# Unread matrix products of the first phase gathered in one run, and an earlier split of layer 1's last weights

### What does this kernel compute?

```python
def _attn_ref(q, k, v, beta):            # (4, 8, 768, 48), a delta rule over 768 times
    k_n = k / (np.linalg.norm(k, axis=-1, keepdims=True) + 1e-06)
    state = np.zeros((B, H, D, D), dtype=np.float32)
    for t in range(S):
        kt, vt, bt = (k_n[:, :, t], v[:, :, t], beta[:, :, t, None])
        y[:, :, t] = np.einsum('bhd,bhde->bhe', q[:, :, t], state)
        v_old = np.einsum('bhde,bhd->bhe', state, kt)
        state = state + bt[:, :, :, None] * np.einsum('bhd,bhe->bhde', kt, vt - v_old)

def _moe_ref(x, w_in, w_out):            # (3072, 384) by (384, 2048) by (2048, 384)
    h = x @ w_in
    g = np.where(h >= 1, h, np.where(h <= -1, 0.0, (h + 1) ** 2 / 4))
    return g @ w_out

def _moe2_ref(x, w_in, w_out):
    r = np.maximum(x @ w_in, 0.0)
    return (r * r) @ w_out
# result: _moe2_ref(_moe_ref(attention, reshaped to (3072, 384)))
```

### Which lines change?

Seven `keep_busy` calls that stood between the items of the first phase are taken out. Behind the last gram matrix the small unread products go from 18 to 28 (each is two instructions in the trace), the calls tied to steps of the inverse from four of three 128-column blocks to two of four, and one call of four blocks behind them is gone. Three waits that the removed calls held stand in front of the small products. In layer 1, both halves of the split of the last weight group move to the front of their step: on ScalarE ahead of the copies of a solution (`solved`), on VectorE ahead of `clamp`.

```diff
-        SPACED = 18
-        BUSY_AT = (20, 23, 26, 29)
+        SPACED = 28
+        BUSY_AT = (24, 27)
...
                 if f == 1 and t:
                     drain(0, t - 1)
+                if split_at(n) and split_at(n)[1] == NG - 1:
+                    split_weights(*split_at(n))
                 k = solve_at(t, f)
...
-                if split_at(n):
+                if split_at(n) and split_at(n)[1] < NG - 1:
                     split_weights(*split_at(n))
...
             keys_by_queries(0)
             keys_by_queries(1)
-            keep_busy(2 * P, spare_ps)
             keys_by_queries(2)
-            keep_busy(2 * P, spare_ps)
             gram_of(B)
-            keep_busy(2 * P, spare_ps)
             keys_by_queries(B - 1)
-            keep_busy(2 * P, spare_ps)
             for m in range(B + 1, 2 * B):
                 gram_of(m)
-                keep_busy(2 * P, spare_ps)
+            pe.wait_ge(mask_ready, 2)
+            pe.wait_ge(eye_ready, 2)
+            pe.wait_ge(gram_ready, 2)
             for _ in range(SPACED):
                 pe.matmul(spare_ps[0:BLK, 0:BLK], eye[:, 0:BLK], later[:, 0:BLK], start=True, stop=True)
             for j in BUSY_AT:
                 pe.wait_ge(inv_chain, inv_count(j))
-                keep_busy(3 * P, spare_ps)
+                keep_busy(4 * P, spare_ps)
             pe.wait_ge(inv_chain, CH)
-            keep_busy(4 * P, spare_ps)
             keep_busy(3 * P, spare_ps)
             for part in range(HALVES):
                 first_solve(0, part)
...
             def first_step(n):
                 t, f = divmod(n, NF)
+                if split_at(n) and split_at(n)[1] == NG - 1:
+                    split_weights(*split_at(n))
                 if n >= CROWDED:
                     clamp(n)
-                if split_at(n):
+                if split_at(n) and split_at(n)[1] < NG - 1:
                     split_weights(*split_at(n))
```

### Where does the old version spend its time?

One profiled execution on the slowest core, in us unless ns is written; L12 is line 12 of the kernel. 1 busy time (PEld: TensorE's weight loads), 2 busy tenths in 40 slices (PEclk: granted clock), 3 DMA queues, 4 the chain that ended last, 5 costly groups with the idle time before them and its releaser, 6 DMA issues.

```text
span 989.3 us, 23866 instructions
## 1 busy us (share of the span) xinstructions
PE 975.0 (99%) x9996; PEld 789.0 (80%) x9996; DVE 601.7 (61%) x1480; ACT 407.6 (41%) x690; POOL 41.2 (4%) x58
## 2 busy tenths in 40 slices
PE   8999999999999999999999999999999999999998
PEld 7678778777877787787778888888888888888887
DVE  7689878887878797879646773433434334333332
ACT  6467544343434344343435553332333233333332
POOL 6710000000000000000000000000000000000000
PEclk9999999999999999999999999999999999999999
DMA  8431232013101301110004511001010010000000
GB/s 276 134 98 48 68 93 80 17 34 94 44 26 34 95 34 34 35 52 26 2 13 134 181 37 65 1 13 52 1 64 1 1 64 1 32 1 1 32 1 32
DMA packets 28842, 50.72 MB, mean 51 GB/s; under 512 B 2368, under 2 KB 17728, under 8 KB 28736
## 3 DMA queue, kind: packets, MB, share of 16 engines
q1 hardware_dynamic: 28736, 49.19, 15.3%
HBM read 39.75 MB, written 9.44 MB: 50 GB/s over the span
## 4 chain that ended last, share of the span: by engine, by line
PE 94%; DVE 3%; ACT 2%; issue 1%; DMA 0%; DVEq 0%; ACTq 0%
PE psum L1345 39%; PE psum L1321 38%; PE psum L1071 3%; PE psum L1241 2%; PE psum L1157 2%; PE psum L1096 2%; PE psum L1224 1%; PE psum L1208 1%; PE psum L1215 1%; PE psum L1044 1%; PE psum L1022 1%; DVE act_g L1650 1%; DVE tmp L1502 1%; PE psum L1172 1%; PE psum L1041 1%
## 5 line engine op out<-in xcount | busy, mean ns | idle before, releaser
L1321 PE MATMUL psum<-x_hi,w 128*128 128x512 f32 x1152 | 390.3, 394 | 0.8 <-issue 0.8
L1345 PE MATMUL psum<-g_hi,w 128*128 128x512 f32 x1152 | 389.7, 393 | 0.0
L1321 PEld LDWEIGHTS psum<-x_hi,w 128*128 128x128 f32 x1152 | 216.1, 188 | 49.0 <-issue 1.2
L1345 PEld LDWEIGHTS psum<-g_hi,w 128*128 128x128 f32 x1152 | 216.1, 188 | 48.5 <-issue 2.0
L1656 DVE TENSOR_TENSOR g_lo<-act_g,g_hi 128x512 fp32r<-128x512 f32 x192 | 132.3, 689 | 173.6 <-ACT g_hi L899 173.5
L1345 PE MATMUL psum<-g_lo,w 128*128 128x512 f32 x576 | 224.3, 389 | 0.0
L1321 PE MATMUL psum<-x_lo,w 128*128 128x512 f32 x576 | 224.0, 389 | 0.0
L899 ACT ACTIVATE g_hi<-act_g 128x512 fp32r<-128x512 f32 x192 | 121.3, 632 | 244.4 <-PE psum L1345 185.4
L1650 DVE TENSOR_TENSOR act_g<-act_g 128x512 f32<-128x512 f32 x96 | 66.4, 692 | 112.6 <-ACT act_g L892 112.6
L1345 PEld LDWEIGHTS psum<-g_lo,w 128*128 128x128 f32 x576 | 108.2, 188 | 21.3
L1321 PEld LDWEIGHTS psum<-x_lo,w 128*128 128x128 f32 x576 | 108.2, 188 | 21.2
(11 more groups left out here) (145 smaller groups left out, 642.0 us busy)
## 6 DMA issues: line engine op xcount, KB each, us to landing
kt_sb<-in_k_t SPq DMA_DIRECT2D x24, 256.0 KB, 4.0
qt_sb<-in_q_t SPq DMA_DIRECT2D x23, 256.0 KB, 3.5
ring<-in_v_s SPq DMA_DIRECT2D x24, 192.0 KB, 2.8
between_layers<-y_out SPq DMA_DIRECT2D x6, 768.0 KB, 4.3
x_sb<-between_layers SPq DMA_DIRECT2D x6, 768.0 KB, 5.5
result<-y_out SPq DMA_DIRECT2D x5, 768.0 KB, 3.9
gram_or_states<-in_k_s SPq DMA_DIRECT2D x15, 192.0 KB, 2.5
wi_st<-in_w_in SPq DMA_DIRECT2D x7, 384.0 KB, 3.7
```

The lines of the kernel that those rows point to most:

```text
L1321: ins = pe.matmul(h_ps[n % 2][:, :], w_in_part(layer, f // GW, part)[:, kt, fs], x[:, kt, :], start=(at == 0), stop=(at == len(terms) - 1))
L1345: ins = pe.matmul(acc[kt][:, :], w_out_part(layer, f // GW, part)[:, f % GW, ds], g[n % 2][:, :], start=(f == 0 and j == 0), stop=(f == NF ...
```

### How long did it take before?

| | before |
|---|---|
| median of 3 runs | 990.17 us |
| lowest, highest | 989.78, 992.71 us |
| profiled execution: time, span | 990.97 us, 989.3 us |
| TensorE (PE) busy | 975.0 us, 99% |
| VectorE (DVE) busy | 601.7 us, 61% |
| ScalarE (ACT) busy | 407.6 us, 41% |
| GpSimd (POOL) busy | 41.2 us, 4% |
| chain that ended last | PE 94%, DVE 3%, ACT 2%, issue 1% |

### What did the forecast say?

The prediction took TensorE's own queue as the limit where the change first acts: 6.8 us gained ahead of the first solution plus 0.4 us from the split, about 7.2 us, giving 983.0 us, range 981.5 to 988.5.

### What happened to the run time?

| | before | after |
|---|---|---|
| median of 20 runs | 990.5 us | 987.95 us |
| lowest, highest | 989.13, 992.71 us | 984.91, 991.95 us |
| profiled execution: time, span | 990.97, 989.3 us | 987.94, 986.2 us |
| PE busy | 975.0 us | 967.5 us |

A forecast was written before the change was run, and what follows sets the result against it.

The forecast's parts named there:

- TensorE's queue bounds the first phase: First phase: TensorE's own queue is the limit; without seven unread products the first solution starts at 38.1 us, 6.8 us gained.
- the last gram product: First phase, following ScalarE's order with its durations: this product comes at 30.2 to 32.2 us once the spacers are gone.
- the small products: Behind the last gram product: 20 small instructions added to 36 that took 2.06 us, 1.1 us more; 3.2 us in the sum.
- the dense blocks: Behind the small instructions, ahead of the first solution: 19 blocks become 11 and take 2.7 us, 2.0 us less.
- All that stands behind the first solution moves along with it: From the first solution through the first tile: all hangs on that start and should move along with the 6.8 us gained.
- strongest way to slower: First phase: TensorE's clock may rise late without dense products, some 8 us lost, 995 us; slower was given 0.08.
- The split of the last weights: First tile: splitting ahead of the copies removes waits of 1.48 and 0.82 us; 0.4 us counted, as a clamp is delayed.

### Why the forecast of 983.0 us missed, at 987.95 us

The forecast was faster by 7.2 us, 6.8 us of it ahead of the first solution; the kernel became faster by 2.6 us (ratio 0.9973, 0.9961 to 0.9984). The time lies near the slow end of the stated range, 981.5 to 988.5 us, but most of the gain is missing. The main cause: a block of TensorE's own code came 3.75 us late behind bulk loads, and TensorE stood for 2.29 us and then ran at half its clock for 6.8 us.

**TensorE's queue bounds the first phase: right.** Taking out seven unread products of 1.15 us and shortening the run behind the items moved the first solution's start from 45.01 to 37.73 us, 7.28 us where 6.8 us were forecast (the forecast's own 45.01 - 38.1 gives 6.9 us). The single terms held too: the last gram product ran from 30.06 to 32.15 us (forecast 30.2 to 32.2), the small products took 3.0 us (3.2), the dense blocks 2.6 us (2.7).

**All that stands behind the first solution moves along with it: wrong, and this is the step that failed.** From the first solution to layer 1's first product TensorE took 21.88 us instead of 17.26 us, and of 7.28 us only 2.66 us reached that product. The main cause is a block of TensorE's own code that came late. In the traces this code comes in packets of 16 KB, which the profile counts to the same 16 DMA engines as the data. At one place in TensorE's queue the next block is fetched; before, TensorE got there at 47.66 us, when the DMA engines were idle, and the block came at once. The loads that stand around it do not move with TensorE: seven of them, 1.8 MB, start when VectorE has turned the inverse, at 36.9 us before and after the change. TensorE now gets to that place at 40.37 us, with 1.22 MB of them still to start, and the block comes at 44.12 us. By then TensorE had run out of code: it stood for 2.29 us in the middle of a group of products. Two runs show it from both sides. With the seven loads moved behind the first chunk's outputs, the changed kernel had no pause, took 17.29 us from the first solution to layer 1, and took 983.58 us in all (ratio 0.9931, 0.9916 to 0.9946), 0.6 us above the forecast. With nothing changed in the kernel before but the start of those loads, so that they met the block, TensorE stood for 2.28 us in the same group of products and the time rose to 994.61 us (ratio 1.0031, 1.0006 to 1.0057; single runs from 986.68 to 998.21 us). Moved behind the outputs in the kernel before, where they had met no block, the loads change nothing (990.98 us, ratio 1.0002). With only four of the seven early, the changed kernel had no pause either (984.3 us); nearly all of the four had started when TensorE got to the place.

The Trainium skill, page "Runtime: NRT & Kernel Launch", section "Instruction fetch mechanics", says that the sequencer fetches code in 16 KiB blocks through a DMA queue of its own, and that crossing a block's boundary is mostly hidden. The trace agrees on the size (80 packets of 16,384 bytes); on the hiding the measurement decides: hidden before, 2.29 us in the open after.

**The clock: the right danger, at the wrong place.** The forecast's strongest way to slower was that TensorE's clock would rise late without the dense products among the items. It rose earlier than before (34.9 us against 41.2 us in the records of the granted clock). But it fell to 1.2 GHz at 48.6 us, behind the pause, until 55.4 us, and a group of 32 small products took 0.80 us instead of 0.48 us. The lead shrank from 4.77 us at the pause's end to 2.66 us, so about 2.1 us went to the clock, beside 2.5 us for the pause. That a pause is enough was shown by itself: with the loads out of the way and a wait of 2.8 us put in by hand, the clock fell for 13.7 us and the kernel took 991.84 us instead of 983.58 us (7.9 us more by the ratios to the kernel before). The Trainium skill, page "TensorE: Matmul & The Clock Gate", section "HAM oscillation — how this bites in real kernels", tells of waits for DMA that put the engine back at the lower level; the traces here agree, at 0.50 to 0.51 of full speed behind the two pauses for code, and show the same behind one for GpSimd.

**The split of the last weights: right in size, with another reason for what is lost.** VectorE's wait of 1.48 us and TensorE's idle time of 0.82 us are gone, step 14's first product gained 1.0 us, and about half of it was left at step 16 (2.64 us of lead before the split, 3.16 us behind it), where 0.4 us were forecast. The forecast counted 0.4 us since the second half's split would delay a clamp. The lead was still 3.79 us at step 15's first product (140.80 against 144.59 us); it shrank at the products behind that step, which start 1.19 us behind the last product instead of 0.33 us, as TensorE waited 0.81 us for a load of keys. The split alone took 990.47 us (ratio 0.9995, 0.9985 to 1.0005), so its time alone can't tell it from nothing.

What stays open: the changed kernel's runs lie further apart (984.91 to 991.95 us) than those of before (989.13 to 992.71 us). One execution of the changed kernel was profiled, so how often the block is late, and by how much, is not shown. Nor is it shown what held up the block's start, its place behind other packets or the way in which the DMA engines choose among queues. Three traces with a pause show the clock low for 6.8, 10.2 and 13.7 us, which fits that spread, but it was not followed run by run.

### What carries over to other kernels?

When work on one engine is moved earlier, list what does not move with it: loads released by another engine, and the engine's own code blocks, which here came late when the DMA engines were full of data. In a stretch of many small matrix products look for "issue" idle time in the middle of a group, and set the times of the instruction queue's packets beside those of the bulk loads; here it was worth about 4 us (987.95 against 983.58 us) to let 1.8 MB of loads that nobody needed yet start later. Where a pause of TensorE makes the clock fall, count both: 2.29 us of pause cost 4.6 us here, 2.8 us cost 7.7 us.

### What did the runs show of the hardware?

- A code block that was due while 1.8 MB of loads were under way (1.22 and 1.09 MB of them not yet started) came 3.75 us and 3.5 us late, and TensorE went on 1.3 to 1.4 us after its packet had ended (45.10 to 46.37 us; 53.16 to 54.54 us). In the six other traces (the kernel before among them) the block came within 0.7 us of TensorE's getting there. One of these had 1.0 MB of loads ahead of the block, of which 0.03 MB had not started; it was not late.
- Behind pauses of 2.28, 2.29 and 2.8 us the granted clock fell from 1.00 to 0.5. Pauses of 0.6 us among the same products (VectorE's copies ahead of the first outputs) and one of 1.36 us at 139.1 us (changed kernel, loads late) were followed by no fall.
- Dense 128-column blocks took 0.58 us each at the lower level, 0.25 us at the higher. In three executions the records show the clock high for 6.8 us as early as 12 us, and low again until 36 to 39 us. Ahead of that fall, too, TensorE had stood for 2.1 to 2.8 us, from about 15 us on; the one of the kernel before with late loads reached layer 1 1.4 us sooner.
